# The second MLP of an attention kernel in seven products of 2x2 blocks

### What is the reference?

```python
def _attn_ref(q, k, v, n_global, n_local):       # 4 batches, 8 heads, 768 positions, 64 wide
    scores = scale * np.matmul(q, k.transpose(0, 1, 3, 2)) + bias
    scores = np.where(keep, scores, -1000000000.0)
    a = np.exp(scores - np.max(scores, axis=-1, keepdims=True))
    a = a / (np.sum(a, axis=-1, keepdims=True) + 1e-09)
    return np.matmul(a, v)

def _moe_ref(x, w_in, w_out):                    # x 3072 x 512, w_in 512 x 2048, w_out 2048 x 512
    h = x @ w_in
    return (h * np.cos(h)) @ w_out

def _moe2_ref(x, w_in, w_out):                   # the same shapes
    h = np.maximum(x @ w_in, 0.0)
    return h * h @ w_out

def reference(**kwargs):
    attn_out = _attn_ref(**attn_kwargs)
    x = attn_out.transpose(0, 2, 1, 3).reshape(B * S, H * D)
    return _moe2_ref(_moe_ref(x, ...), ...)
```

### Which lines change?

The second MLP works on three duos of tiles (1,024 tokens) in place of six tiles. In a duo the up product is cut into 8 folds of 256 hidden features. A fold is a 2x2 block product, done as seven products of sums and differences of blocks (Winograd's form of Strassen) where eight were. A product up is 6 matmuls; products 3 to 6 accumulate onto the PSUM banks of products 0 to 2 after VectorE or ScalarE has taken the bank's sum so far. The down product is done likewise, product after product, over the 8 folds, 6 matmuls a step.

- Weights: VectorE sums and ScalarE and VectorE split 112 blocks (128 x 256, high and low) of weight factors, nearly all in pairs 9 to 46 of the first MLP, three or four in a pair where the pair's number modulo 8 is 1 to 6. They go to DRAM, and each of the 336 products of the second MLP loads one (256 KB) into a ring of 11 slots.
- Inputs: 7 factors of y's blocks, of two chunks each, are summed by GpSimd and split by ScalarE and VectorE.
- g: VectorE sums the products into the blocks of h; the squares are made by ScalarE and VectorE; GpSimd makes four sums of each fold's blocks. In the down phase ScalarE and VectorE split one block for each step.
- Output: it comes transposed, is turned in 32x32 blocks by VectorE, and is stored in 4 DMAs for 256 KB, with runs of 128 B in DRAM.
- SBUF: one pool of 103 blocks of 128x512, whose places move from duo to duo.
- In the attention's start, the loads of q and k and the moves of tails are issued one group earlier.

```diff
+    ROLE = (0, 2, 1, 0, 1, 2, 1)
+    FOLDS = FC // 2
+    DUOS = TILES // 2
+    DUO = 2 * FOLDS * 7
+    SLOTS = 11
...
+    A11, A12, A21, A22, S1, S2 = range(6)
+    A_MADE = ((0, A11, None, None), (3, A12, None, None), (6, A22, None, None), (4, A11, A21, ALU.subtract),
+              (1, A21, A22, ALU.add), (2, S1, A11, ALU.subtract), (5, A12, S2, ALU.subtract))
+    B_MADE = ((0, 0, None), (1, 0, (1, 0)), (2, 0, (3, 0)), (3, 2, None), (6, 0, (2, 0)), (5, 3, None), (4, 1, (3, 1)))
+    B_POS = {k: n for n, (k, _, _) in enumerate(B_MADE)}
...
+    def up_bank(t, i, k):
+        return (5 + 4 * t + 3 * i + ROLE[k]) % 8
+    def down_bank(t, s, k):
+        return (5 + 4 * t + 2 * ROLE[k] + s) % 8
...
+    MADE_IN, count = {}, 0
+    for n, p in enumerate(p for p in range(9, 47) if p % 8 in range(1, 7)):
+        MADE_IN[p] = range(count, count + 4 - n % 2)
+        count += 4 - n % 2
...
+    w2_dram = nc.dram_tensor("w2_dram", (2, FOLDS, 7, P, 2, 2 * P), F32, kind="Internal").ap()
...
+            def load_ring(m):
+                t, n = divmod(m, DUO)
+                down, n = divmod(n, 7 * FOLDS)
+                i, k = (n % FOLDS, n // FOLDS) if down else divmod(n, 7)
+                if t == 0:
+                    u = 7 * (FOLDS * down + i) + A_POS[k]
+                    sp.wait_ge(w2_stored[u % 4], 16 * (u // 4 + 1))
+                if m < SLOTS:
+                    sp.wait_ge(hidden_ready, STEPS - FC + 4 + m + 1)
+                else:
+                    sp.wait_ge(product_done, m - SLOTS + 1)
+                sp.dma_start(ring(m).bitcast(F32), w2_dram[down, i, k]).then_inc(ring_loaded[m % SLOTS], 16)
 
...
+            def store_out(o):
+                t, n = divmod(o, 8)
+                block, half = divmod(n, 2)
+                d, side = ((0, 0), (1, 1), (0, 1), (1, 0))[block]
+                row, col = NT * (2 * t + side), P * (2 * d + half)
+                sp.wait_ge(y_turned, o + 1)
+                for a in range(4):
+                    at = slice(32 * a, 32 * a + 32)
+                    sp.dma_start(out[row:row + NT, col:col + P][:, at].rearrange("(j x) b -> x j b", x=32),
+                                 y_out(o, 1)[at].rearrange("x (j b) -> x j b", b=32)).then_inc(out_stored[o % 2], 16)
 
...
+            def make_t(t, i):
+                n = FOLDS * t + i
+                b11, b12, t1, t2, b21, t3, b22, t4 = (g_block(t, i, k) for k in (0, 1, 1, 2, 3, 4, 5, 6))
+                if t == 0 and i == FOLDS - 2:
+                    for c in range(KC):
+                        pool.wait_ge(w2_stored[c], 16 * (MADE_ALL // KC))
+                        pool.wait_ge(y_stored[c], 16 * TILES)
+                if t > 0 and i == FOLDS - 1:
+                    for o in out_stored:
+                        pool.wait_ge(o, 64 * 4 * t)
+                pool.wait_ge(b22_ready, n + 1)
+                pool.wait_ge(b12_ready, n + 1)
+                pool.tensor_tensor(t3, b22, b12, ALU.subtract).then_inc(t_made, 1)
+                pool.wait_ge(b11_ready, n + 1)
+                pool.tensor_tensor(t1, b12, b11, ALU.subtract).then_inc(t_made, 1)
+                pool.wait_ge(t_made, 4 * n + 2)
+                pool.tensor_tensor(t2, b22, t1, ALU.subtract).then_inc(t_made, 1)
+                pool.wait_ge(b21_ready, n + 1)
+                pool.wait_ge(t_made, 4 * n + 3)
+                pool.tensor_tensor(t4, b21, t2, ALU.subtract).then_inc(t_made, 1)
+            for t in range(DUOS):
+                for i in range(FOLDS):
+                    make_t(t, i)
+                if t + 1 < DUOS:
+                    for v in range(14):
+                        sum_b(t + 1, v)
 
...
+            def up_fold(t, i):
+                q = 10 * t + i
+                if i == 0:
+                    pe.wait_ge(x2_lo_ready, 14 * (t + 1))
+                    if t > 0:
+                        pe.wait_ge(c12_ready, q)
+                if i == 1 and t == 0:
+                    for s in out_copied:
+                        pe.wait_ge(s, 2 * TILES)
+                elif i == 1:
+                    pe.wait_ge(c11_ready, q - 1)
+                if i == 2 and t == 0:
+                    pe.wait_ge(h_copied, STEPS)
+                if i >= 2:
+                    for s in (c11_ready, c12_ready, c21_ready):
+                        pe.wait_ge(s, q - 1)
+                for k in range(7):
+                    m = up_product(t, i, k)
+                    pe.wait_ge(ring_loaded[m % SLOTS], 16 * (m // SLOTS + 1))
+                    product_waits(q, k)
+                    to = psum[:, up_bank(t, i, k)]
+                    for c in range(2):
+                        hi, lo = (ring(m)[:, part, P * c:P * c + P] for part in range(2))
+                        pe.matmul(to, hi, x2(t, k, c, 0), start=(k < 3 and c == 0), stop=False, skip_group_check=(k >= 3))
+                        pe.matmul(to, hi, x2(t, k, c, 1), start=False, stop=False, skip_group_check=(k >= 3))
+                        last = pe.matmul(to, lo, x2(t, k, c, 0), start=False, stop=(c == 1), skip_group_check=(k >= 3))
+                    last.then_inc(product_done, 1)
+            def down_fold(t, k, i):
+                q, m, r = 10 * t + FOLDS, down_product(t, k, i), 7 * FOLDS * t + FOLDS * k + i
+                if i == 0 and k != 1 and k < 3:
+                    for s in (c11_ready, c12_ready, c21_ready):
+                        pe.wait_ge(s, q - 2 if k == 0 else q - 1)
+                if i == 0 and k == 1:
+                    pe.wait_ge(c11_ready, q)
+                    pe.wait_ge(c12_ready, q - 1)
+                pe.wait_ge(ring_loaded[m % SLOTS], 16 * (m // SLOTS + 1))
+                pe.wait_ge(step_ready, r + 1)
+                for s in range(2):
+                    if i == 0:
+                        product_waits(q + s, k)
+                    to = psum[:, down_bank(t, s, k)]
+                    hi, lo = (ring(m)[:, part, P * s:P * s + P] for part in range(2))
+                    one, end, on = k < 3 and i == 0, i == FOLDS - 1, k >= 3
+                    pe.matmul(to, hi, g_step(r, 0), start=one, stop=False, skip_group_check=on)
+                    pe.matmul(to, hi, g_step(r, 1), start=False, stop=False, skip_group_check=on)
+                    last = pe.matmul(to, lo, g_step(r, 0), start=False, stop=end, skip_group_check=on)
+                last.then_inc(product_done, 1)
...
+            def keep_p1(q, m, bank):
+                act.wait_ge(product_done, m + 1)
+                if q >= 2:
+                    act.wait_ge(c21_ready, q - 1)
+                else:
+                    act.wait_ge(g_lo_ready, STEPS)
+                act.copy(kept(q, 0), psum[:, bank]).then_inc(p1_copied, 1)
+            def fold_up(t, i):
+                q, b11 = 10 * t + i, g_block(t, i, 0)
+                keep_p1(q, up_product(t, i, 0), up_bank(t, i, 0))
+                act.wait_ge(product_done, up_product(t, i, 3) + 1)
+                act.activation(b11, psum[:, up_bank(t, i, 3)], ACT.Relu).then_inc(c11_ready, 1)
+                act.wait_ge(c11_ready, q + 1)
+                act.activation(b11, b11, ACT.Square).then_inc(b11_ready, 1)
...
+            def sum_a(u, tiles):
+                n, m = divmod(u, 7)
+                one, two, op = A_MADE[m][1:]
+                if not op:
+                    return
+                dve.wait_ge(w2_loaded, 32 * (n + 1))
+                if tiles > 0:
+                    dve.wait_ge(y_stored[u % 4], 16 * tiles)
+                if u >= 4:
+                    dve.wait_ge(w2_stored[u % 4], 16 * (u // 4))
+                if m > 4:
+                    dve.wait_ge(w2_summed, 4 * n + m - 3)
+                one, two = (a_made(7 * n + x)[:, 1] if x in (S1, S2) else a_blocks[:, x] for x in (one, two))
+                dve.tensor_tensor(a_made(u)[:, 1], one, two, op).then_inc(w2_summed, 1)
+            def low_a(u):
+                one, op = A_MADE[u % 7][1], A_MADE[u % 7][3]
+                hi, lo = a_made(u)[:, 0], a_made(u)[:, 1]
+                dve.wait_ge(w2_hi_ready, u + 1)
+                dve.tensor_tensor(lo.bitcast(F32R), lo if op else a_blocks[:, one], hi, ALU.subtract).then_inc(w2_split, 1)
...
+            def sum_p15(q, m, bank):
+                dve.wait_ge(product_done, m + 1)
+                dve.wait_ge(p1_copied, q + 1)
+                if q >= 2:
+                    dve.wait_ge(c22_ready, q - 1)
+                dve.tensor_tensor(kept(q, 1), psum[:, bank], kept(q, 0), ALU.add).then_inc(p15_summed, 1)
...
+            def sum_c21(q, m, bank, to):
+                dve.wait_ge(product_done, m + 1)
+                dve.tensor_tensor(to, psum[:, bank], kept(q, 0), ALU.add).then_inc(c21_ready, 1)
+            def squares(c_ready, b_ready, q, block):
+                dve.wait_ge(c_ready, q + 1)
+                dve.scalar_tensor_tensor(out=block, in0=block, scalar=0.0, in1=block,
+                                         op0=ALU.max, op1=ALU.mult).then_inc(b_ready, 1)
...
```

(86 more changed lines are left out.)

443 lines of the change are left out of this document (316 added, 127 removed).

### What does the profiler show before the change?

One profiled execution on the slowest core, in us unless ns is written; L12 is line 12 of the kernel. 1 busy time (PEld: TensorE's weight loads), 2 busy tenths in 40 slices (PEclk: granted clock), 3 DMA queues, 4 the chain that ended last, 5 costly groups with the idle time before them and its releaser, 6 DMA issues.

```text
span 1228.0 us, 17916 instructions
## 1 busy us (share of the span) xinstructions
PE 1203.9 (98%) x6096; PEld 980.3 (80%) x6096; DVE 588.2 (48%) x1320; ACT 587.7 (48%) x1212; POOL 611.7 (50%) x689
## 2 busy tenths in 40 slices
PE   6789999999999999999999999999999999999998
PEld 4667888788888888788888888888888888888887
DVE  5567666666666666665556423323223223223222
ACT  4667777677767776777444322222222222222212
POOL 5468866556665566556544334333333333333332
PEclk9899999999999999999999999999999999999999
DMA  5434444334433544342265431131131321311211
GB/s 131 125 91 110 111 106 132 94 96 133 120 94 94 147 107 103 93 127 86 78 187 147 137 124 43 52 114 50 62 105 49 95 68 52 120 44 52 86 44 60
DMA packets 190116, 118.80 MB, mean 97 GB/s; under 512 B 102848, under 2 KB 154176, under 8 KB 190016
## 3 DMA queue, kind: packets, MB, share of 16 engines
q1 hardware_dynamic: 190016, 117.56, 34.1%
HBM read 96.54 MB, written 20.97 MB: 96 GB/s over the span
## 4 chain that ended last, share of the span: by engine, by line
PE 95%; ACT 1%; DVE 1%; DMA 1%; SPq 1%; issue 1%; POOL 0%; ACTq 0%; DVEq 0%; POOLq 0%
PE psum L575 14%; PE psum L577 14%; PE psum L576 14%; PE psum L594 8%; PE psum L599 7%; PE psum L601 7%; PE psum L600 7%; PE psum L596 7%; PE psum L595 7%; PE psum L670 4%; PE psum L634 3%; PE psum L655 3%; DMA raw<-in_q_dram 1%; PE psum L609 0%; ACT probs L789 0%
## 5 line engine op out<-in xcount | busy, mean ns | idle before, releaser
L489 POOL TENSOR_SCALAR w_out_hi<-w_out_raw 128x512 fp32r<-128x512 f32 x192 | 132.8, 692 | 552.2 <-PE psum L601 312.4
L575 PE MATMUL psum<-x_parts,w_in_hi 128*128 128x512 f32 x768 | 299.2, 390 | 2.8 <-ACT hs L822 2.8
L577 PE MATMUL psum<-x_parts,w_in_lo 128*128 128x512 f32 x768 | 299.0, 389 | 0.0
L576 PE MATMUL psum<-x_parts,w_in_hi 128*128 128x512 f32 x768 | 298.8, 389 | 0.0
L491 POOL TENSOR_TENSOR w_out_lo<-w_out_raw,w_out_hi 128x512 fp32r<-128x512 f32 x192 | 262.9, 1369 | 16.0
L1038 DVE TENSOR_TENSOR g_lo<-act_a,g_hi 128x512 fp32r<-128x512 f32 x192 | 145.4, 757 | 215.1 <-ACT g_hi L834 210.1
L824 ACT ACTIVATE hs<-psum 128x512 f32<-128x512 f32 x96 | 57.4, 598 | 363.0 <-PE psum L577 363.0
L575 PEld LDWEIGHTS psum<-x_parts,w_in_hi 128*128 128x128 f32 x768 | 144.2, 188 | 33.4 <-issue 3.8
L577 PEld LDWEIGHTS psum<-x_parts,w_in_lo 128*128 128x128 f32 x768 | 144.2, 188 | 30.1
L576 PEld LDWEIGHTS psum<-x_parts,w_in_hi 128*128 128x128 f32 x768 | 144.2, 188 | 29.7
L594 PE MATMUL psum<-g_hi,w_out_hi 128*128 128x512 f32 x384 | 157.8, 411 | 0.6 <-POOL w_out_lo L491 0.6
(11 more groups left out here) (74 smaller groups left out, 1500.1 us busy)
## 6 DMA issues: line engine op xcount, KB each, us to landing
w_out_raw<-in_moe_w_out_dram SPq DMA_DIRECT2D x192, 256.0 KB, 2.7
vals<-in_v_dram SPq DMA_DIRECT2D x80, 112.0 KB
w_stage<-in_moe_w_in_dram SPq DMA_DIRECT2D x32, 256.0 KB, 3.0
w_dram<-w_stage SPq DMA_DIRECT2D x16, 512.0 KB, 3.3
y_dram<-y_stage SPq DMA_DIRECT2D x24, 256.0 KB, 3.9
x_raw<-y_dram SPq DMA_DIRECT2D x6, 1024.0 KB, 5.5
out_dram<-y_stage SPq DMA_DIRECT2D x24, 256.0 KB, 3.3
raw<-in_k_dram SPq DMA_DIRECT2D x144, 32.0 KB, 2.1
```

Of the source, the lines that this page charges most:

```text
L575: pe.matmul(to, hi, x[:, 0, c], start=(c == 0), stop=False)
L576: pe.matmul(to, hi, x[:, 1, c], start=False, stop=False)
L577: last = pe.matmul(to, lo, x[:, 0, c], start=False, stop=(c == KC - 1))
```

### How long did it take before?

| | |
|---|---|
| time, median of 3 (lowest, highest) | 1227.28 us (1226.15, 1229.29) |
| the profiled execution: time, span | 1229.87 us, 1228.0 us |
| PE (TensorE matmul) busy | 1203.9 us, 98% |
| DVE (VectorE) busy | 588.2 us, 48% |
| ACT (ScalarE) busy | 587.7 us, 48% |
| POOL (GpSimd) busy | 611.7 us, 50% |
| TensorE clock granted, mean | 0.995 |
| DMA: mean rate, share of 16 engines | 97 GB/s, 34.1% |
| loads of output weights, 256 KB each | 192, landing after 2.7 us |
| stores of the output, 256 KB each | 24, landing after 3.3 us |

### What was predicted before the run?

The prediction took TensorE to bound the kernel, busy throughout the second MLP. Its terms summed as 1227 - 65 + 5 + 5 + 2 + 6 = 1180 us, with a range of 1165 to 1208 us.

### Faster or slower?

The kernel now needs 2.8% more time.

The changed kernel is slower: 1262.11 us, the median of four runs (1259.02 to 1263.75), against 1227.36 us (1226.15 to 1229.29) before, a ratio of 1.0279 with a 95% interval from 1.0259 to 1.0299. The profiled execution took 1259.02 us, with a span of 1257.2 us.

A forecast was written before the change was run, and what follows sets the result against it.

The forecast's parts named there:

- The gain: Second MLP: matmuls fall from 2304 to 2016, and the 288 that go are worth 65 us.
- Attention pairs: First MLP: VectorE has 13 of a pair's 14 us filled; 5 us of its waits reach TensorE.
- pairs of 14 us for the whole first MLP: First MLP: a pair takes about 14 us, with VectorE busy for 65% of it, about 9 us.
- it fits, with a few short waits: Up phase: a fold's 9.5 us hold 8 VectorE operations of 0.7 us and 4 GpSimd ones of 1.35 us.
- Six changes between phases and a seam: The six changes between phases and the seam of the MLPs cost about 5 us.
- The stores may starve the ring: Second MLP: stores in 128 B runs, atop the ring's 193 GB/s, may starve it for a moment: 2 us.
- The end: Kernel's end: two sums, two turns and eight stores stand where a copy and a store stood: 6 us more.
- The strongest way to the other side: First MLP: VectorE's 105 factors, 120 us, delay g, over half reaching TensorE: 1235 us; slower was given 4%.

The follow-up runs named there:

- the last and fastest kernel built here: Changed kernel with loads of y, sums, stores and order edited, last fold reordered, 14 weight factors moved into folds, two squares to ScalarE, those factors' stores earlier: 1186.91 us.

### Why was the prediction wrong?

1180 us with a range of 1165 to 1208 was forecast, as 65 us gained and 18 us given back; 1262 us was measured. The gain came, but about 102 us were given back. The main cause: VectorE and ScalarE run fixed lists, and the change put into them operations that wait for late loads, for late stores and for GpSimd, ahead of work that TensorE needs. Four edits that leave all the work in and only move loads, stores, sums and the order of the lists took the kernel from 1262.1 to 1193.1 us, 69 of the 102 us.

The step that failed: the forecast held the busy time of an engine's new work against the time of a pair or a fold, found that it fits, and priced the waits at a few us. It did not ask what each new operation waits for and what stands behind it. Term by term:

- The gain was right. 288 matmuls went, one every 0.2267 us, 65 us. In the last and fastest kernel built here the second MLP's phases take 76.2 to 78.4 us, apart from the first up phase, against a least of 76.2, and the kernel takes 1186.9 us, near the forecast. Some 5 us of that come from an earlier start, which the forecast did not price.
- Attention pairs, forecast as the place where VectorE is nearly full, 5 us: right. VectorE's busy time rose from 65 to 83 us in a stretch of 100 us, and these pairs lost 4 us.
- The last pairs of the first MLP: the forecast took pairs of 14 us for the whole first MLP. The last ones have no attention and last 10.9 us, and they got weight factors and all factors of y for the first duo. From pair 42 to the first fold 25 us were lost, where nothing was priced but a share of 5 us. Putting the factors of y later in the pairs' lists alone took the kernel to 1250.8 us; leaving out the weight factors behind pair 38 took it to 1225.8 us, with the gain in the folds.
- The up phase, "it fits, with a few short waits": 33 us were lost there. Eight VectorE operations of 0.7 us a fold were counted; those with two SBUF inputs took 0.85 to 1.5 us on average while GpSimd worked, and three of the first duo's folds went to 15 us where 9.5 was enough. It took both, the weight factors still made there and GpSimd's sums: without either the folds fell to 9.5 to 10.8 us. With GpSimd's sums given to VectorE alone the kernel took 1235.4 us, 27 us less, though VectorE had 50% more operations in a fold. The forecast held GpSimd's 5.4 us a fold against GpSimd's own time only.
- Six changes between phases and a seam, 5 us: too small, and not the main loss. What stands at the changes (the last fold of each duo, the first eight down steps, the first fold of the second and third duo) is 18 us, of which 12 are in the up phases' 33. In the middle of the first two duos' down phases 22 us more were lost, where ScalarE stood before blocks of y asked for too late, which no term held. Issuing these loads four steps earlier alone gave 1239.9 us, 22 us less.
- The stores may starve the ring, 2 us: not seen. No wait of TensorE names the ring at up to 201 GB/s; what the stores cost was VectorE's wait for their buffers, and issuing them four steps earlier alone gave 1254.4 us, 8 us less.
- TensorE's clock had no term. Of the 93 us lost from pair 42 to the last matmul 65 were gaps, and 24 were matmuls at the lower clock behind them. With the four edits these were 20 and 4 us, so some 20 of their 69 us came by way of the clock.
- The end, 6 us more: 4.4 us measured. The start was not priced at all: the first MLP's down steps begin 7.4 us earlier, and about 5 us of that come from the loads of q and k one group earlier (1267.4 us with them put back).
- The strongest way to the other side, VectorE over-full in the first MLP at 1235 us, had the right sign and engine, but not the place: the attention pairs, where it put the loss, were not the ones.

The four single edits (loads of y, sums by VectorE, stores, order) took 22, 27, 8 and 11 us off, and together 69: 1193.1 us. So these were separate waits and not one shortage. What stays open is the rest in the last pairs, 59 us to the first fold in the fastest version where 49 would do; a wait of 3.5 us for a load of y stands there, and an earlier load was not tried. Open too is whether four weight factors a pair fit into the attention's pairs.

### What carries over to other kernels?

Count an engine's room pair by pair in the stage where the work lands, and not by the mean of a longer stage; then ask of every new operation in a fixed list what it waits for and what stands behind it. An engine that works four steps ahead of TensorE needs its loads, and the stores that free its buffers, issued four steps and the transfer's time before TensorE gets there. Idle time of GpSimd is not free where VectorE works on two SBUF inputs: here 4 sums of 0.69 us on VectorE were 27 us cheaper over the kernel than 4 of 1.4 us on GpSimd.

### What did the runs show of the hardware?

- VectorE against GpSimd, in the changed kernel: a subtraction of 128x256 from two SBUF blocks took 0.42 us with no GpSimd instruction beside it and up to 1.52 us with GpSimd's sums running; a square of 128x512 took 0.68 us and up to 1.71 us; sums with one input in PSUM took 0.69 us either way.
- Gaps in TensorE's stream cost twice. Behind gaps of 3.0 to 6.1 us the granted clock fell from its upper to its lower level (1.2 GHz) for a while, though not behind each one of 3.0 us (behind two of three). It is 0.90 on the mean from 718 to 824 us, where there were gaps of 4.6, 3.3, 3.3 and 3.0 us, and 1.00 from 900 to 990 us, where none was over 2.1 us. At the lower level matmuls came 0.427 us apart where they came 0.227 apart. The mean over the span was 0.977, and 0.994 with the gaps mostly removed (1186.9 us).
- DMA took the ring's 256 KB a product beside the stores in runs of 128 B without a wait of TensorE: 185 to 201 GB/s in the changed kernel, and 210 GB/s at a share of 0.74 with the four edits.
